# A fused attention, mixing and gated-MLP kernel: attention state kept in PSUM, x split from PSUM, 1/2pi moved into w_theta

**Trace summary.** One profiled execution on the slowest core, in us unless ns is written; L12 is line 12 of the kernel. 1 busy time (PEld: TensorE's weight loads), 2 busy tenths in 40 slices (PEclk: granted clock), 3 DMA queues, 4 the chain that ended last, 5 costly groups with the idle time before them and its releaser, 6 DMA issues.

```text
span 404.0 us, 5864 instructions
## 1 busy us (share of the span) xinstructions
PE 377.8 (94%) x2410; PEld 354.5 (88%) x2410; DVE 219.5 (54%) x318; ACT 119.1 (29%) x189; POOL 115.5 (29%) x82
## 2 busy tenths in 40 slices
PE   6577989798998999999999999999999999999997
PEld 5566777577798999999999999899889999999996
DVE  4888778789959931512126455154254117448414
ACT  1343234134456522111122231236343511212000
POOL 4356445346329962000002451013602300000000
PEclk9898899699999999999999999999999999999999
DMA  7943333334304532000000323001500000000214
GB/s 230 368 151 105 105 105 110 100 106 147 141 2 112 150 105 77 2 0 2 0 2 0 106 69 89 0 0 30 154 2 0 2 0 2 0 0 2 97 60 156
DMA packets 15578, 29.15 MB, mean 72 GB/s; under 512 B 2112, under 2 KB 4288, under 8 KB 15552
## 3 DMA queue, kind: packets, MB, share of 16 engines
q1 hardware_dynamic: 15552, 28.79, 22.0%
HBM read 25.63 MB, written 3.15 MB: 71 GB/s over the span
## 4 chain that ended last, share of the span: by engine, by line
PE 83%; DVE 9%; issue 2%; ACT 2%; DMA 1%; SPq 1%; POOL 1%; POOLq 0%
PE bank L452 68%; PE bank L426 10%; DVE xl L667 3%; DVE xh L665 3%; PE bank L401 2%; PE bank L395 2%; DMA q_in<-in_qT 1%; ACT x L544 1%; DVE turns L726 1%; ACT turns L559 1%; DVE zi L719 1%; DVE size L730 1%; DVE whole L724 0%; DVE ring L714 0%; POOL ks L818 0%
## 5 line engine op out<-in xcount | busy, mean ns | idle before, releaser
L452 PE MATMUL bank<-wtok,ring 128*128 128x384 f32 x576 | 100.6, 334 | 1.5 <-DVE ring L714 1.5
L452 PEld LDWEIGHTS bank<-wtok,ring 128*128 128x128 f32 x576 | 99.8, 188 | 2.1 <-DVE ring L714 1.8
L452 PE MATMUL bank<-wsg_hi,ring 128*128 128x384 f32 x192 | 48.8, 334 | 0.0
L426 PE MATMUL bank<-wtheta_hi,xh 128*128 128x512 f32 x48 | 22.6, 471 | 14.4 <-DVE xl L667 14.4
L714 DVE TENSOR_TENSOR ring<-x,ring 128x768 fp32r<-128x768 f32 x16 | 18.2, 1144 | 31.5 <-ACT ring L581 31.5
L452 PEld LDWEIGHTS bank<-wsg_hi,ring 128*128 128x128 f32 x192 | 34.6, 188 | 0.0
L831 POOL TENSOR_TENSOR win_lo<-stage,win_hi 128x512 fp32r<-128x512 f32 x8 | 13.2, 1660 | 74.6 <-ACT win_hi L597 74.6
L452 PE MATMUL bank<-ring,win_hi 128*128 128x384 f32 x128 | 32.5, 334 | 0.0
L452 PE MATMUL bank<-ring,wch_hi 128*128 128x384 f32 x128 | 32.4, 334 | 0.0
L452 PE MATMUL bank<-ring,wout_hi 128*128 128x384 f32 x128 | 32.4, 334 | 0.0
L452 PE MATMUL bank<-wsg_lo,ring 128*128 128x384 f32 x96 | 32.1, 334 | 0.0
(11 more groups left out here) (82 smaller groups left out, 655.8 us busy)
## 6 DMA issues: line engine op xcount, KB each, us to landing
q_in<-in_qT SPq DMA_DIRECT2D x12, 256.0 KB, 3.2
kT_in<-in_kT SPq DMA_DIRECT2D x12, 256.0 KB, 3.7
k_in<-in_k SPq DMA_DIRECT2D x12, 256.0 KB, 4.0
v_in<-in_v SPq DMA_DIRECT2D x12, 256.0 KB, 2.6
outT<-x SPq DMA_DIRECT2D x16, 192.0 KB, 1.9
stage<-in_w_tok_rT SPq DMA_DIRECT2D x6, 384.0 KB, 4.7
stage<-in_w_tok_iT SPq DMA_DIRECT2D x6, 384.0 KB, 3.0
stage<-in_w_sgT SPq DMA_DIRECT2D x6, 384.0 KB, 3.1
```

What stands on the lines that cost most here:

```text
L426: mm = pe.matmul(bank_theta[:, :], a, w[:, m, :], start=(m == 0 and n == 0), stop=(m == DT - 1 and n == 2))
L452: mm = pe.matmul(banks[n][:, 0:cols], still[a], move[w], start=(k == 0 and j == 0), stop=(k == p.k - 1 and j == 2))
```

**Starting point.**

| what | before |
|---|---|
| time, median of 3 runs | 405.0 us (400.65 to 407.01) |
| span of the profiled execution | 404.0 us |
| TensorE matmul busy | 377.8 us (94%) |
| VectorE busy | 219.5 us (54%) |
| ScalarE busy | 119.1 us (29%) |
| GpSimd busy | 115.5 us (29%) |
| TensorE busy, 140 to 404 us | 261.1 of 264 us |
| TensorE / VectorE busy, 70 to 100 us | 25.3 / 25.3 of 30 us |

**Computes.**

```python
def _attn_ref(q, k, v):            # B=2, H=8, S=768, D=64
    for t in range(S):
        state = gamma * state + outer(k[:, :, t], v[:, :, t])
        y[:, :, t] = scale * q[:, :, t] @ state

def _moe_ref(x, w_theta, w_tok_r, w_tok_i, w_ch):   # x: [2, 768, 512]
    theta = x @ w_theta
    zr, zi = x * cos(theta), x * sin(theta)
    y = einsum('ts,bsd->btd', w_tok_r, zr) + einsum('ts,bsd->btd', w_tok_i, zi)
    u = x + y
    return u + maximum(u @ w_ch, 0.0)
# then _moe2_ref: gelu(x @ w_in), normalise one half, mix over tokens with w_sg,
# gate the other half, @ w_out, add x
```

**Modification.** The state of a batch is summed in one PSUM bank over its chunks: k is multiplied by a decay that is counted from the end of the sequence (`k_state_decay`, one column set for each chunk), so contributions add up without rescaling, and VectorE multiplies the bank by a factor for each chunk (`sdec[:, c]`) when it writes `st`. The copy or addition into `st_sum` is gone. ScalarE writes `xh` straight from `bank_y`, VectorE subtracts it from `bank_y` to give `xl`, and `x` is stored after that. `w_theta` is multiplied by 1/2pi as it is split, so `bank_theta` holds turns; VectorE reads it there to make `whole` and `frac`, and ScalarE takes the absolute value (`size`). On TensorE theta(i-1) now stands ahead of x_rows(i-1).

```diff
@@ -103,7 +103,8 @@
-        sdec = small.take("sdec", [P, PAIRS])
+        ksdec = small.take("ksdec", [P, CHUNKS, H])
+        sdec = small.take("sdec", [P, CHUNKS - 1, PAIRS])
@@ -126,20 +127,19 @@
-        st_sum = a2.take("st_sum", [P, PAIRS * HD])
-        turns = a2.take("turns", [P, 2, D])
+        frac = a2.take("frac", [P, 2, D])
-        size = a2.take("size", [P, 2, D])
+        size = a2.take("size", [P, D])
-        bank_y, bank_delta, bank_xn, bank_theta = banks[4:8]
+        bank_y, bank_state, bank_xn, bank_theta = banks[4:8]
@@ -301,6 +300,7 @@
                 if i == 0:
                     sp.dma_start(qdec[:, :, :], q_decay).then_inc(qdec_in, 16)
                     sp.dma_start(kdec[:, :], k_decay).then_inc(kdec_in, 16)
+                    sp.dma_start(ksdec[:, :, :], k_state_decay).then_inc(ksdec_in, 16)
                 if before > 0:
                     sp.wait_ge(scores_done, before)
                 sp.dma_start(kT_in[:, slot, :], kT[b, c]).then_inc(kT_arrived[slot], 16)
@@ -369,16 +369,17 @@
             def delta(i):
+                c = i % CHUNKS
                 pe.wait_ge(k_ready, i + 1)
                 pe.wait_ge(v_arrived[i % IN_SLOTS], 16 * (i // IN_SLOTS + 1))
                 n = i - i // CHUNKS
                 if n >= 1:
-                    pe.wait_ge(state_summed, n)
+                    pe.wait_ge(state_ready, n)
                 for h in range(H):
                     r, p = h % 2, h // 2
-                    mm = pe.matmul(bank_delta[r * HD:(r + 1) * HD, p * HD:(p + 1) * HD],
+                    mm = pe.matmul(bank_state[r * HD:(r + 1) * HD, p * HD:(p + 1) * HD],
                                    ks[:, i % 2, h * HD:(h + 1) * HD], v_in[:, i % IN_SLOTS, h * HD:(h + 1) * HD],
-                                   start=True, stop=True)
+                                   start=(c == 0 and p == 0), stop=(p == PAIRS - 1), skip_group_check=True)
                 mm.then_inc(delta_done, 1)
             def outputs(i):
@@ -419,7 +420,7 @@
                 if i == 0:
                     pe.wait_ge(wtheta_ready, DT)
                 if i >= 1:
-                    pe.wait_ge(turns_ready, i)
+                    pe.wait_ge(frac_ready, i)
                 for m in range(DT):
                     hi, lo = xh[:, i % 2, m * P:(m + 1) * P], xl[:, i % 2, m * P:(m + 1) * P]
                     for n, (a, w) in enumerate(((hi, wtheta_hi), (hi, wtheta_lo), (lo, wtheta_hi))):
@@ -515,8 +516,8 @@
                 if i == NCH:
                     wide(phases[0], only=HEAD)
                 if i >= 1:
+                    theta(i - 1)
                     x_rows(i - 1)
-                    theta(i - 1)
                 if i < NCH:
                     outputs(i)
@@ -537,10 +538,16 @@
         def _(act):
             for n in range(DT):
                 act.wait_ge(stage_in[n], 16)
-                act.activation(wtheta_hi[:, n, :], stage[:, n, 0:D], ACT.Copy).then_inc(wtheta_hi_ready, 1)
+                act.activation(wtheta_hi[:, n, :], stage[:, n, 0:D], ACT.Copy, scale=INV_2PI).then_inc(wtheta_hi_ready, 1)
+
+            def store_xh(i):
+                act.wait_ge(y_done, i + 1)
+                if i >= 2:
+                    act.wait_ge(theta_done, i - 1)
+                act.activation(xh[:, i % 2, :], bank_y[:, :], ACT.Copy).then_inc(xh_ready, 1)
             def store_x(i):
-                act.wait_ge(y_done, i + 1)
+                act.wait_ge(xl_ready, i + 1)
                 act.activation(x[:, :, i * P:(i + 1) * P], bank_y[:, :].rearrange("p (m t) -> p m t", m=DT),
                                ACT.Copy).then_inc(x_stored, 1)
@@ -551,24 +558,22 @@
                     act.wait_ge(zi_ready, i - 1)
                 act.activation(xn[:, i % 2, :], bank_xn[:, :], ACT.Copy).then_inc(xn_stored, 1)
-            def to_turns(i):
-                act.wait_ge(theta_done, i + 1)
-                if i >= 2:
-                    act.wait_ge(sin_ready, i - 1)
-                    act.wait_ge(size_ready, i - 1)
-                act.activation(turns[:, i % 2, :], bank_theta[:, :], ACT.Copy, scale=INV_2PI).then_inc(turns_ready, 1)
-
-            def sines(i):
+            def sine(i):
                 act.wait_ge(frac_ready, i + 1)
                 if i >= 2:
                     act.wait_ge(zi_ready, i - 1)
-                act.activation(sin[:, i % 2, :], turns[:, i % 2, :], ACT.Sin, scale=TWO_PI).then_inc(sin_ready, 1)
+                act.activation(sin[:, i % 2, :], frac[:, i % 2, :], ACT.Sin, scale=TWO_PI).then_inc(sin_ready, 1)
+                if i >= 1:
+                    act.wait_ge(cos_ready, i)
+                act.activation(size[:, :], frac[:, i % 2, :], ACT.Abs).then_inc(size_ready, 1)
+
+            def cosine(i):
                 act.wait_ge(size_ready, i + 1)
                 if i == 0:
                     act.wait_ge(half_ready, 2)
                 if i >= 2:
                     act.wait_ge(zr_ready, i - 1)
-                act.activation(cos[:, i % 2, :], size[:, i % 2, :], ACT.Sin, scale=-TWO_PI, bias=half_pi[:, :]).then_inc(cos_ready, 1)
+                act.activation(cos[:, i % 2, :], size[:, :], ACT.Sin, scale=-TWO_PI, bias=half_pi[:, :]).then_inc(cos_ready, 1)
             def split(r):
@@ -598,12 +603,15 @@
             for i in range(NCH + 1):
                 if i >= 1:
+                    store_xh(i - 1)
+                if i >= 2:
+                    sine(i - 2)
+                if i >= 1:
                     store_x(i - 1)
                 if i >= 2:
-                    sines(i - 2)
+                    cosine(i - 2)
                 if i >= 1:
                     store_xn(i - 1)
-                    to_turns(i - 1)
                 if 1 <= i <= PRE:
                     split_weight(i - 1)
                 if i == NCH - 2:
@@ -611,7 +619,8 @@
                         split(r)
             for n in range(PRE, YDEAD):
                 split_weight(n)
-            sines(NCH - 1)
+            sine(NCH - 1)
+            cosine(NCH - 1)
@@ -653,19 +662,14 @@
             def split_wtheta():
                 for n in range(DT):
                     dve.wait_ge(wtheta_hi_ready, n + 1)
-                    dve.tensor_tensor(wtheta_lo[:, n, :], stage[:, n, 0:D], wtheta_hi[:, n, :],
-                                      ALU.subtract).then_inc(wtheta_ready, 1)
+                    dve.scalar_tensor_tensor(wtheta_lo[:, n, :], stage[:, n, 0:D], INV_2PI, wtheta_hi[:, n, :].bitcast(F32),
+                                             ALU.mult, ALU.subtract).then_inc(wtheta_ready, 1)
             def split_x(i):
-                xT = x[:, :, i * P:(i + 1) * P]
-                dve.wait_ge(x_stored, i + 1)
+                dve.wait_ge(xh_ready, i + 1)
                 if i >= 2:
                     dve.wait_ge(theta_done, i - 1)
-                hi = xh[:, i % 2, :].rearrange("p (m t) -> p m t", m=DT)
-                dve.tensor_copy(hi, xT).then_inc(xh_ready, 1)
-                dve.wait_ge(xh_ready, i + 1)
-                dve.tensor_tensor(xl[:, i % 2, :].rearrange("p (m t) -> p m t", m=DT), xT, hi,
-                                  ALU.subtract).then_inc(xl_ready, 1)
+                dve.tensor_tensor(xl[:, i % 2, :], bank_y[:, :], xh[:, i % 2, :], ALU.subtract).then_inc(xl_ready, 1)
             def mask(i):
                 if i == 0:
@@ -679,31 +683,18 @@
             def state(i):
-
                 c, n = i % CHUNKS, i - i // CHUNKS + 1
                 dve.wait_ge(delta_done, n)
+                if i >= 2:
+                    dve.wait_ge(y_done, i - 1)
                 if i == 0:
                     dve.wait_ge(sdec_in, 16)
-                if n >= 2:
-                    dve.wait_ge(state_ready, n - 1)
-                if c == 0:
-                    dve.tensor_copy(st_sum[:, :], bank_delta[:, 0:PAIRS * HD]).then_inc(state_summed, 1)
-                else:
-                    for r in range(2):
-                        rs = slice(r * HD, (r + 1) * HD)
-                        dve.tensor_tensor(st_sum[rs, :].rearrange("p (m e) -> p m e", m=PAIRS),
-                                          bank_delta[rs, 0:PAIRS * HD].rearrange("p (m e) -> p m e", m=PAIRS),
-                                          st[rs, (c - 1) % 2, :, rs], ALU.add).then_inc(state_summed if r else state_half, 1)
-                dve.wait_ge(state_summed, n)
-                if i >= 2:
-                    dve.wait_ge(y_done, i - 1)
-                if i == 0:
                     dve.wait_ge(state_zeroed, 2)
                     dve.wait_ge(pe_warm, 1)
                 for r in range(2):
                     rs = slice(r * HD, (r + 1) * HD)
-                    dve.tensor_tensor(st[rs, c % 2, :, rs], st_sum[rs, :].rearrange("p (m e) -> p m e", m=PAIRS),
-                                      sdec[rs, :].unsqueeze(2).broadcast_to([HD, PAIRS, HD]),
+                    dve.tensor_tensor(st[rs, c % 2, :, rs], bank_state[rs, 0:PAIRS * HD].rearrange("p (m e) -> p m e", m=PAIRS),
```

(53 more changed lines are left out.)

**After the run.** The kernel now needs 4.8% less time.

The kernel after takes 383.5 us (median of 4 runs, 382.75 to 384.64) where the kernel before took 403.4 us beside it (4 runs, 400.65 to 407.01): a ratio of 0.952, 95% interval 0.945 to 0.959. The profiled execution's span is 382.4 us against 404.0 us, 21.6 us less.

A forecast was written before the change was run, and what follows sets the result against it. The prediction held that no engine is full in the attention loop, where TensorE waits for a chain on ScalarE and VectorE. Savings of 12.5 (waits) + 4.5 (clock) - 0.3 (load) = 16.7 us from 405 gave about 388 us, range 381 to 396.

The forecast's parts named there:

- The term for the waits: Attention loop: of TensorE's 14.4 us of waits for the low part of x in ten steps, 12.5 us would go.
- The price under it: Attention loop: the new VectorE pass for xl costs like the plain product of the same size, 0.69 us.
- The reason given for the waits: Attention loop: theta waits for copy, cast and subtraction, 3.15 us in all; VectorE, 84% busy, casts late in some steps.
- VectorE was not the limit by its load: Attention loop after the change: VectorE loses cast (1.12 us a step), state sum and size, so it doesn't become the limit.
- The transposes behind theta: TensorE's order in the loop: theta should start with almost no wait although the transposes now come behind it.
- The clock: TensorE in the loop: 6.9 us of full-speed time lost; with fewer gaps half or more returns, 4 to 5 us.
- the extra load: Start of the kernel: one more small load costs perhaps 0.3 us.
- The rival forecast: Attention loop: another wait of like length replaces the chain, clock keeps falling, about 401 us; chance of within 2%: 0.07.

**Why the prediction was right, and where its account fell short.**

**The outcome.** Predicted were 388 us, 381 to 396; measured 383.5. The main cause is that TensorE's waits for the split x in the attention loop, 14.4 us in ten steps before, are 0.7 us after, so that a step falls from 8.2 us to the 7.0 us of TensorE's own work. TensorE's idle time in the loop fell by 13.6 us and its busy time for the same matmuls by 6.7 us, together the 20.3 us by which the loop is shorter; the wide products behind it gave the last 1.3 of 21.6 us.

**The term for the waits** was 12.5 of 14.4 us; it measured 13.7 us. The price under it held: the new VectorE pass, PSUM and SBUF in, was put at 0.69 us and took 0.692 us. There was luck in it: it was read from a product with both inputs in SBUF that ran while GpSimd was idle (at 67.56 us, say, between 66.25 and 69.37 us), and no reason was given why the new pass should be like that one and not like the subtraction that it replaces. The old one, from SBUF alone, took 1.42 us in most steps. All calls of that pass, before (first fence) and after (second), duration in ns as minimum, median and maximum:

```profile
L667 DVE TENSOR_TENSOR xl<-x,xh x12: 693/1412/1635, 15.7 to 114.6; 128x512 fp32r<-128x512 f32 x12
```

```profile
L672 DVE TENSOR_TENSOR xl<-bank,xh x12: 691/692/693, 14.5 to 93.8; 128x512 fp32r<-128x512 f32 x12
```

So half of the old pass was GpSimd: at 107.81 us, where GpSimd had run out of work, the old pass took 0.69 us as well, and the cast ahead of it 0.43 instead of 1.12 us. A PSUM operand doesn't make every pass shorter: `whole`, with one input, took 427 ns from SBUF in the kernel before and 692 ns from PSUM after (medians of 12). The Trainium skill, "SBUF — State Buffer", section "Who interferes with whom", says that a VectorE instruction with two SBUF inputs contends with a GpSimd instruction that reads SBUF, and one with at most one SBUF input, outside the 2-port modes, doesn't. The traces agree, with 1412 against 692 ns for xl.

**The reason given for the waits was right for most of them, but it left out a second chain.** The prediction put nearly the whole wait down to the chain from an output to the next theta (copy 0.61, cast 1.12, subtraction 1.42 us), with VectorE late in some steps. In the kernel before, seven of the ten waits are of that chain alone: 0.93 to 0.99 us in five steps, 1.62 us at the end of the first batch, where the last chunk's product k by v is left out and covers nothing, and 0.20 us in the last. The other three, 2.4 to 2.8 us, are that chain and a late VectorE: x was stored at 23.55, 34.86 and 69.86 us, the cast began at 24.69, 35.66 and 71.35, which is 1.1, 0.8 and 1.5 us later. At the longest VectorE was still on size, begun behind GpSimd's qs (69.37 us):

```profile
70.04 1.38 DVE L730 TENSOR_SCALAR size<-turns 128x512 int32<-128x512 int32 x1
...
71.35 1.26 DVE L665 CAST xh<-x 128x512 fp32r<-128x512 f32 x1
```

So by these rows lateness is 3.4 of the 14.4 us of waits. It belongs to a second chain, from theta through turns, whole, fraction and size to VectorE's next xl, since VectorE takes its work in order. Before, that chain was only a little shorter than the first: theta 3.02, turns 0.60, whole 0.43, fraction 0.69, size 0.43, cast 1.12 and subtraction 1.42 us are 7.7 us without the hand-overs, against steps of 8.2.

That is what the prediction missed: shortening the first chain is not enough if the second stays or grows. With x split from PSUM and theta ahead of the transposes, and nothing else changed, the kernel took 397.3 us, 4.8 us less than before, because the new order had put the transposes and their copy, 0.97 us, ahead of turns, and size met qs (1.38 instead of 0.43 us): the second chain set the step, 7.97 us. With the turns pass put back right behind theta, and no work taken off any engine, the same kernel took 386.6 us, 15.6 of the 18.6 us that lie between 402.2 us and the 383.5 us of the kernel after (measured apart); with the size pass moved to ScalarE instead it took 387.9 us. The other way round, with everything of the change but the split and the order, it took 393.9 us, 8.3 us less than before: VectorE was hardly late any more, the three long waits were gone (the longest was 1.54 us), and the first chain still set the step, 8.15 us. In the kernel after, VectorE reads theta's bank itself, so no copy stands ahead of whole, and size is off VectorE: neither chain is longer than TensorE's own 7.0 us (0.7 us of waits for xl in all). No run has the split alone, with the transposes still ahead of theta.

**That VectorE was not the limit by its load** was said of the kernel after, and it holds with more load: with the old state sum put back it is 87% busy (43.5 of 50 us) and the time is 383.7 us, the same as without. What mattered in the steady steps was where its passes stand, not how many they are. The state sum in PSUM gave nothing measurable with the rest of the change in place; without the rest it was not tried.

**The transposes behind theta** were taken to be harmless. They are needed there: with the transposes first again, and nothing else changed, the kernel took 389.4 us and TensorE waited 7.8 us for the stored x.

**The clock** was put at 4 to 5 us; in the profiled pair it gave 4.9 us by the granted clock. Between the first thetas and the end of the loop, the slow stretches of the kernel before lay behind its long waits (0.67, 0.64 and 0.50 of full speed in the thetas behind them); they went with the waits. What is left after, 3.2 us, lies in the first chunks, as was forecast: the first theta takes 5.41 us behind a wait of 3.1 us for k. But the profiled run of the kernel before, with a mean clock of 0.979, was slower than most: in its 20 further runs the median is 0.987, which is 0.013 x 400.5 = 5.2 us lost, and the four runs of the kernel after lost 1.5 to 3.4 us (0.996 to 0.991). An estimate from these for a usual pair of runs is 2 to 4 us, so for a usual run the term was somewhat high, as was the 405.0 us from which the forecast subtracts. The forecast of 0.3 us for the extra load isn't seen: GpSimd scales the first k at 13.8 us in both kernels.

**The rival forecast,** another wait of like length between xh and xl or on ScalarE, with 401 us, did not come: ScalarE holds 25.5 us of work in 50 us, writes xh right behind the output, and sine and size fit behind it. The forecast saved 16.7 us, the profiled pair shows 21.6. The difference: 1.2 us more of waits (13.7 for 12.5), 0.4 us more of clock (4.9 for 4.5), 0.3 us for the load that cost nothing, 1.3 us of the wide products, and 1.8 us (6.7 - 4.9) of TensorE's busy time that the mean clock doesn't account for and that no run took apart; together 5.0 us. By medians less came: from 402.2 to 383.5 us it is 18.6 us. The forecast of 388 us was thus too high for two reasons, a starting time 2.8 us too high and a saving 1.9 us too small.

**What to carry to other kernels.**

When an in-order engine waits for a chain of passes on others, write down each closed chain of a step, with the passes that merely stand ahead in program order, and shorten all that are longer than its own work. When you reorder one engine, look at what the new order puts ahead of a pass on another chain: here that left a quarter of the gain, 4.8 of 18.6 us, and one line moved back in ScalarE's order brought about 11 us more. In the finished kernel, by contrast, putting back two VectorE passes, about 0.8 us a step, cost nothing. Where a VectorE pass with two SBUF inputs overlaps GpSimd's work, one input from PSUM, or a time in which GpSimd is idle, can make it half as long (1412 and 692 ns here).

**What the runs showed of the hardware that was not expected.**

TensorE's clock fell from 2.4 to 1.2 GHz behind waits of moderate length. A theta of 12 matmuls takes 2.75 to 3.06 us at full clock. Waits of the kernel before (timeline, idle in brackets), and the same thetas in its chain:

```profile
38.87 0.50 PE L426 MATMUL bank<-wtheta_hi,xh 128*128 128x512 f32 x1 [2.36 <-DVE xl L667]
...
56.91 0.50 PE L426 MATMUL bank<-wtheta_hi,xh 128*128 128x512 f32 x1 [1.62 <-DVE xl L667]
...
74.33 0.80 PE L426 MATMUL bank<-wtheta_hi,xh 128*128 128x512 f32 x1 [2.83 <-DVE xl L667]
```

```profile
38.87 4.60 PE bank L426 x12
...
56.91 3.04 PE bank L426 x12
...
74.33 5.49 PE bank L426 x12
```

Busy time and granted clock around the last of them (stretch and length in us; busy us of PE, PEld, DVE, ACT and POOL with counts; granted clock; DMA share; GB/s): the clock is still full while TensorE works ahead of the wait, and at half speed, 1.2 GHz, behind it.

```profile
70.00:71.50 1.50, 1.50 (x26) 1.08 (x22) 1.47 (x3) 0.67 (x2) 1.50 (x2) 1.00 0.63 205
71.50:74.30 2.80, 0.01 (x1) 0.00 (x0) 2.77 (x3) 1.17 (x2) 2.23 (x2) 0.86 0.84 265
74.30:77.00 2.70, 2.67 (x6) 2.16 (x7) 2.60 (x6) 0.00 (x0) 0.00 (x0) 0.50 0.01 3
77.00:80.00 3.00, 3.00 (x9) 2.37 (x8) 0.86 (x2) 0.14 (x1) 0.00 (x0) 0.50 0.00 0
80.00:82.00 2.00, 2.00 (x26) 1.71 (x24) 1.44 (x3) 0.46 (x1) 0.00 (x0) 0.92 0.00 0
```

In the chains of the kernel before, the kernel after and five variants, each theta behind a wait of up to 1.62 us that stands in them ran in about 3.0 us (the first theta, behind the wait for k, aside). Those behind 2.36, 2.48 and 2.83 us (kernel before), 2.37 us (x split from PSUM and theta ahead of the transposes, nothing else changed) and 2.50 us (the same with the turns pass right behind theta) took 4.3 to 5.5 us. With size moved to ScalarE instead, a wait of 1.72 us was enough once (4.61 us) and one of 2.65 us did no harm (3.02 us, granted clock 1.00 from 42.6 to 46.0 us), so the wait alone does not decide it; what does, the runs don't show. The theta behind such a wait lost another 1.3 to 2.5 us.

The other finding is what the order against GpSimd does to one VectorE pass with the same operands: size took 1384 ns (median of 12) in the kernel with x split from PSUM and theta ahead of the transposes, where GpSimd's qs was mostly under way, and 426 ns with the turns pass one place earlier, where it mostly came ahead of qs. Within the kernel before it is the same: begun at 45.32 us, ahead of qs (45.54), size took 0.43 us, begun at 70.04 us, behind qs (69.37), 1.38 us.
